# Local attention in two bursts a tile, not three, inside a fused attention, gated convolution and MLP kernel

## The chip, the core and the metric

The kernel runs on one core of one Trainium2 chip. The metric is the device time of one execution in microseconds (us), the median over several runs. TensorE is called PE below (PEld is its weight load), VectorE DVE, ScalarE ACT, GpSimd POOL, and SyncE SP.

## What is computed

Inputs are q, k, v of 4 batches, 8 heads, 768 positions and head size 64, with 8 memory keys and values for each head. All is float32. Attention is local, in chunks of 32 queries:

```
for c in range(nc):                      # 24 chunks of 32 queries
    k_full = concat(mem_k, k[c*32-16 : c*32+32+8])
    scores = (q_c @ k_full.T) / 8
    a = exp(scores - max(scores)); a = a / (sum(a) + 1e-9)
    out[c] = a @ v_full
x = out as [B, S, 512]
gate = sigmoid(causal 5-tap convolution of x, per channel)
x = (gate * (x @ w_val)) @ w_out
xn = (x - mean) / sqrt(var + 1e-6) * g_ln
result = x + relu(xn @ w_ch1) @ w_ch2     # 512 -> 2048 -> 512
```

## The kernel before

The 3072 positions are cut into NT = 8 tiles of 384, and each tile into SUB = 3 units of 128 queries; a unit is 4 chunks of all 8 heads, and there are 24 units, 0 to 23. The large products are taken in split form: each operand is a high and a low part of a 32-bit format, and `three` (L419 to L423) issues three matmuls for each pair of blocks.

The main loop (PE at L632) is the MLP of tile t, in NB = 16 steps s. In each step PE runs `up(t, s)`, 12 matmuls of 384 columns that make one block of 128 hidden rows in the PSUM banks z, and then `down(t, s - 1)`, 9 matmuls of 512 columns that add the block before it to the three accumulator banks. Between the two stands what belongs to tile n = t + 1: attention units, four blocks of `val` (x @ w_val, steps 6 to 9) and three of `project` (@ w_out, steps 11 to 13). At the last step `transpose_xn` (L563) turns the normalized rows, before the last two `down`s of the tile.

Which unit's attention comes at which step is set by four small tables of numbers, written out by hand (L51 to L71), and every engine walks the same tables in its own order of steps:

- `pv_at`: at this step PE runs `pv(U)` (L474), the product of the values and the transposed probabilities of unit U, into the bank m1. DVE then copies it to x_raw (`x_to_sbuf`, L872), ACT rounds it (`round_x`), POOL makes its low part (`x_lo_part`).
- `qk_at`: PE runs `qk(U)` (L425), the scores, into the first 256 columns of both banks of `scores`. DVE takes the maxima and subtracts them into probs (`maxes`, L822), ACT takes exp (`exps`).
- `inverses_at`: DVE sums and inverts (`inverses`, L844), POOL scales probs (`scale_probs`, L1028).
- `transposes_at`: DVE transposes the scaled probabilities into `probs_t` (`transpose_probs`, L855), in eight instructions for a unit, four for each pair of chunks. There is one buffer `probs_t`, so the transposes of a unit wait for the values of the unit before.

A burst here is a stretch in which PE runs `pv` and `qk` between two full-size matmuls. With b = 3(t + 1), tile t has three bursts: in steps 2, 5 and 10 for t = 0, and in steps 0, 3 and 10 after it. Each holds one `pv` and one `qk`. Units from 24 on do not exist, so tile 6 has two bursts, one with `pv` alone, and tile 7 has none: 19 bursts of `pv` and `qk` and one of `pv`.

A `pv` of the program is 16 matmul instructions, a `qk` 32; in the profile each counts double (32 and 64), since these operands are plain float32. `pv` uses 96 rows and 64 columns of the array, `qk` 64 rows and 32 columns, everything else 128 by 128.

SP loads the keys, queries and values of a unit two units ahead (`load_v`, `load_qk`, L315 to L329), in the iteration after the step that read the buffer, between the loads of `w2` (512 KB in each step, from a copy that the first tile writes to HBM). In tile 0 ACT and POOL also split the last blocks of w_ch1 and w_ch2 into their parts; `up` waits for the parts of w_ch1 in its steps 0, 4, 8 and 12, and POOL makes them at L1020.

## Time and profile before

| | us |
|---|---|
| median of 3 runs | 760.71 (760.45 to 760.81) |
| the profiled execution's own time | 760.15 |
| its span, first to last instruction | 758.4 |

| engine | busy us | share of the span |
|---|---|---|
| PE | 742.5 | 98% |
| PEld | 664.2 | 88% |
| DVE | 385.5 | 51% |
| ACT | 220.7 | 29% |
| POOL | 155.8 | 21% |

The chain of work that ended last is 93% PE. A busy PE is no proof of a full one: matmuls are pipelined, a record lasts until the result has left, and small ones overlap by many. What a matmul costs the kernel is therefore read from the distance between starts, not from its duration.

### The profile page before, as it was taken

The page shows a single profiled execution, that of the slowest core. Times are in us where ns is not written, and L with a number is a line of the kernel's source. Part 1 is how long each engine was busy: PE and PEld are TensorE (multiplying, and loading weights), DVE is VectorE, ACT ScalarE, POOL GpSimd, SP SyncE. Part 2 cuts the span into 40 slices and gives each one's busy share as a digit, 9 for nine tenths or more (in the row PEclk, how much of TensorE's full clock was granted, in tenths as well). Part 3 has the DMA queues.
Part 4 walks back from the last instruction along what each step waited for, and adds up shares of the span by engine and source line. Part 5 has one row for each costly group of instructions (what it writes and reads, how often), then busy time and mean ns, then how long its engine had stood idle before and what let it go on. Part 6 is the DMA issues. An engine that isn't in the chain of part 4 may idle for free.

```text
span 758.4 us, 14114 instructions
## 1 busy us (share of the span) xinstructions
PE 742.5 (98%) x5915; PEld 664.2 (88%) x5915; DVE 385.5 (51%) x780; ACT 220.7 (29%) x396; POOL 155.8 (21%) x147
## 2 busy tenths in 40 slices
PE   6979999999999999999999999999999999999998
PEld 4868998989889898888988899888998989989997
DVE  5865853666346654467435664355743655123112
ACT  3766452322212322123221231213221222112110
POOL 3758454211211112011120111101111111100000
PEclk8799999999999999999999999999999999999999
DMA  7846943564244622455242642435423432225341
GB/s 248 286 132 219 337 145 121 179 225 139 85 139 145 212 99 75 151 182 166 84 136 89 207 167 84 135 107 191 141 86 101 154 112 84 83 94 169 112 138 70
DMA packets 37870, 110.56 MB, mean 146 GB/s; under 512 B 4528, under 2 KB 4656, under 8 KB 37808
## 3 DMA queue, kind: packets, MB, share of 16 engines
q1 hardware_dynamic: 37808, 109.67, 43.9%
q8 instruction: 47, 0.77, 0.4%
q14 instruction: 15, 0.12, 0.1%
HBM read 94.97 MB, written 14.68 MB: 145 GB/s over the span
## 4 chain that ended last, share of the span: by engine, by line
PE 93%; DMA 3%; POOL 1%; issue 1%; DVE 1%; ACT 1%; SPq 0%; POOLq 0%; DVEq 0%; ACTq 0%
PE acc L421 12%; PE acc L423 12%; PE acc L422 12%; PE z L421 12%; PE z L423 11%; PE z L422 11%; PE m L421 5%; PE m L423 5%; PE m L422 5%; PE m L486 3%; PE scores L438 2%; PE scores L563 1%; DMA v<-in_v_first 1%; DMA k<-in_k_t 1%; DMA stage<-in_w_val 1%
## 5 line engine op out<-in xcount | busy, mean ns | idle before, releaser
L938 DVE SCALAR_TENSOR_TENSOR hid_lo<-z,hid_hi 128x384 fp32r<-128x384 f32 x128 | 71.3, 557 | 277.2 <-ACT hid_hi L739 277.0
L421 PE MATMUL z<-xt_hi,w_hi 128*128 128x384 f32 x512 | 173.5, 339 | 1.4 <-POOL w_lo L1020 0.7
L423 PE MATMUL z<-xt_hi,w_lo 128*128 128x384 f32 x512 | 172.3, 337 | 0.0
L422 PE MATMUL z<-xt_lo,w_hi 128*128 128x384 f32 x512 | 172.1, 336 | 0.0
L739 ACT ACTIVATE hid_hi<-z 128x384 fp32r<-128x384 f32 x128 | 62.8, 491 | 347.3 <-PE z L423 347.3
L421 PE MATMUL acc<-w,hid_hi 128*128 128x512 f32 x384 | 153.7, 400 | 2.3 <-issue 2.3
L423 PE MATMUL acc<-w,hid_lo 128*128 128x512 f32 x384 | 151.6, 395 | 0.0
L422 PE MATMUL acc<-w,hid_hi 128*128 128x512 f32 x384 | 151.3, 394 | 0.0
L421 PEld LDWEIGHTS z<-xt_hi,w_hi 128*128 128x128 f32 x512 | 96.2, 188 | 8.0 <-POOL w_lo L1020 1.2
L422 PEld LDWEIGHTS z<-xt_lo,w_hi 128*128 128x128 f32 x512 | 96.2, 188 | 5.3
L423 PEld LDWEIGHTS z<-xt_hi,w_lo 128*128 128x128 f32 x512 | 96.2, 188 | 0.0
L423 PEld LDWEIGHTS acc<-w,hid_lo 128*128 128x128 f32 x384 | 72.0, 187 | 17.4
L421 PEld LDWEIGHTS acc<-w,hid_hi 128*128 128x128 f32 x384 | 72.0, 188 | 16.4 <-issue 2.6
L422 PEld LDWEIGHTS acc<-w,hid_hi 128*128 128x128 f32 x384 | 72.1, 188 | 12.9
L904 DVE SCALAR_TENSOR_TENSOR gate_xn<-x_raw,conv,gate_xn 128x384 f32<-128x384 f32 x112 | 74.1, 662 | 3.0
L867 DVE STREAM_TRANSPOSE probs_t<-probs 32x256 f32<-32x256 f32 x160 | 69.5, 435 | 11.0 <-POOL probs L1033 8.8
L1046 POOL TENSOR_TENSOR h_lo<-gate_xn,h_hi 128x384 fp32r<-128x384 f32 x32 | 32.4, 1013 | 163.8 <-ACT h_hi L715 163.8
L1041 POOL TENSOR_TENSOR x_lo<-x_raw,x_hi 128x512 fp32r<-128x512 f32 x24 | 31.0, 1293 | 158.3 <-ACT x_hi L690 158.3
L1033 POOL TENSOR_TENSOR probs<-probs,row_inv 128x512 f32<-128x512 f32 x23 | 25.8, 1123 | 75.3 <-DVE row_inv L853 75.3
L715 ACT ACTIVATE h_hi<-gate_xn 128x384 fp32r<-128x384 f32 x32 | 16.8, 525 | 81.9 <-DVE gate_xn L910 81.9
L916 DVE BATCH_NORM_STATS2 stats<-y 128x6 f32<-128x512 f32 x23 | 16.0, 696 | 46.2 <-ACT y L728 46.2
L421 PE MATMUL m<-x_hi,wv_hi 128*128 128x384 f32 x116 | 39.2, 338 | 0.0
(138 smaller groups left out, 850.6 us busy)
## 6 DMA issues: line engine op xcount, KB each, us to landing
w<-w_kept SPq DMA_DIRECT2D x112, 512.0 KB, 3.3
k<-in_k_t SPq DMA_DIRECT2D x23, 384.0 KB, 5.5
w_kept<-w SPq DMA_DIRECT2D x16, 512.0 KB, 5.0
v<-in_v_w SPq DMA_DIRECT2D x20, 384.0 KB, 5.0
out_y<-y SPq DMA_DIRECT2D x24, 256.0 KB, 4.5
q<-in_q_t SPq DMA_DIRECT2D x23, 256.0 KB, 5.0
stage<-in_w SPq DMA_DIRECT2D x18, 256.0 KB, 4.6
y<-in_w SPq DMA_DIRECT2D x14, 256.0 KB, 4.1
```

Of the source, the lines that this page charges most:

```text
L421: pe.matmul(dst, sh, mh, start=first, stop=False)
L422: pe.matmul(dst, sh, ml, start=False, stop=False)
L423: return pe.matmul(dst, sl, mh, start=False, stop=last)
L486: last = pe.matmul(m1[part:part + D, col:col + 2 * CHUNK], v_of(U)[:, cp, h, :], probs_t[:, cp, h, :], start=True, stop=True)
L715: act.activation(h_hi[:, j, :], gate(j), ACT.Copy).then_inc(hhi_done, 1)
L739: act.activation(hid_hi[j % 2][:], z[:, j % 2, 0:TILE], ACT.Relu).then_inc(hidhi_done, 1)
L867: last = dve.transpose(probs_t[row:row + CHUNK, pair, :, col:col + CHUNK], probs_of(U)[c * CHUNK:(c + 1) * CHUNK, :, b * CHUNK:(b + 1) * C ...
L904: dve.scalar_tensor_tensor(conv_acc(n, j), x_raw[:, j, k:k + TILE], conv[:, j, k:k + 1], conv_acc(n, j), ALU.mult, ALU.add).then_inc(tap_d ...
L938: dve.scalar_tensor_tensor(hid_lo[j % 2][:], z[:, j % 2, 0:TILE], 0.0, hid_hi[j % 2][:].bitcast(F32), ALU.max, ALU.subtract).then_inc(hidl ...
L1033: pool.tensor_tensor(probs_of(U), probs_of(U), inv, ALU.mult).then_inc(norm_done, 1)
L1041: pool.tensor_tensor(x_lo[:, :, cols], x_raw[:, :, HALO + g * P:HALO + (g + 1) * P], x_hi[:, :, cols].bitcast(F32), ALU.subtract).then_inc ...
L1046: pool.tensor_tensor(h_lo[:, j, :], gate(j), h_hi[:, j, :].bitcast(F32), ALU.subtract).then_inc(hlo_done, 1)
```

## The change

The tables now put two units into a burst from tile 1 on: the values of units b + 1 and b + 2 and the scores of b + 3 in step 0, the values of b + 3 and the scores of b + 4 and b + 5 in step 10. Step 3 has none. In tile 0 the bursts stay in steps 2, 5 and 10, and the last takes the scores of one more unit. For the second unit in a burst there is now a place of its own: units U > 6 with U % 3 == 2 (`right`) keep their scores, and later their values' product, in the upper halves of the two banks `scores`. `probs_t` has two buffers. DVE reads the two banks only when both units' writes are done. The diff (blank lines left out):

```diff
--- before.py
+++ after.py
@@ -48,27 +48,28 @@
 def pv_at(t):
     b = SUB * (t + 1)
-    return {2: b + 1, 5: b + 2, 10: b + 3} if t == 0 else {0: b + 1, 3: b + 2, 10: b + 3}
+    return {2: [b + 1], 5: [b + 2], 10: [b + 3]} if t == 0 else {0: [b + 1, b + 2], 10: [b + 3]}
 def qk_at(t):
     b = SUB * (t + 1)
-    return {2: b + 2, 5: b + 3, 10: b + 4} if t == 0 else {0: b + 2, 3: b + 3, 10: b + 4}
+    return {2: [b + 2], 5: [b + 3], 10: [b + 4, b + 5]} if t == 0 else {0: [b + 3], 10: [b + 4, b + 5]}
 def inverses_at(t):
     b = SUB * (t + 1)
-    return {3: b + 2, 6: b + 3, 11: b + 4} if t == 0 else {1: b + 2, 4: b + 3, 11: b + 4}
+    return ({3: b + 2, 6: b + 3} if t == 0 else {1: b + 3}) | {11: b + 4, 12: b + 5}
 def transposes_at(t):
     b = SUB * (t + 1)
     both = (0, 1)
-    first = {0: (b + 1, both), 3: (b + 2, both)} if t == 0 else {1: (b + 2, both)}
-    return first | {8: (b + 3, (0,)), 9: (b + 3, (1,)), 13: (b + 4, (0,)), 14: (b + 4, (1,))}
+    first = {0: (b + 1, both), 3: (b + 2, both), 8: (b + 3, (0,)), 9: (b + 3, (1,))} if t == 0 else {2: (b + 3, both)}
+    return first | {12: (b + 4, (0,)), 13: (b + 4, (1,)), 14: (b + 5, both)}
 def conv_at(t):
@@ -125,7 +126,7 @@
         ks = [sb(f"k_{r}", [P, HH, 2 * PAIR]) for r in range(2)]
         vs = [sb(f"v_{r}", [P, 2 * H * D]) for r in range(2)]
         probs = [sb(f"probs_{r}", [P, H, WIN]) for r in range(2)]
-        probs_t = sb("probs_t", [PAIR, 2, H, 2 * CHUNK])
+        probs_t = [sb(f"probs_t_{r}", [PAIR, 2, H, 2 * CHUNK]) for r in range(2)]
         first_t = [sb(f"first_t_{r}", [P, DM]) for r in range(2)]
         row_max = sb("row_max", [P, 2, H])
         row_sum = sb("row_sum", [P, 2, H])
@@ -208,7 +209,21 @@
                 return m1[D * hp:D * (hp + 1), i * P:(i + 1) * P]
             return (scores if U == 1 else z)[D * (i % 2):D * (i % 2 + 1), hp, blocks]
+        def right(U):
+            return U > 2 * SUB and U % SUB == 2
+        def cols_of(U):
+            return slice(HH * WIN, H * WIN) if right(U) else slice(0, HH * WIN)
+        def pv_bank(U, i):
+            if right(U):
+                return scores[:, i // 2, HH * WIN + i % 2 * P:HH * WIN + (i % 2 + 1) * P]
+            return m1[:, i * P:(i + 1) * P]
         def x_source(U):
+            if right(U):
+                return scores[:, :, HH * WIN:].rearrange("p a (e n) -> p a e n", e=2)
             if U < SUB:
                 return (scores if U == 1 else z)[:, :, 0:2 * P].rearrange("p e (a n) -> p a e n", a=2)
             return m1[:, :].rearrange("p (a e n) -> p a e n", a=2, e=2)
@@ -402,10 +417,10 @@
                                 load_piece(w1_next)
                                 w1_next += 1
                     load_w2(NB * t + s + RING - 1)
-                    if s - 1 in pv_at(t):
-                        load_v(pv_at(t)[s - 1] + 2)
-                    if s - 1 in qk_at(t):
-                        load_qk(qk_at(t)[s - 1] + 2)
+                    for U in pv_at(t).get(s - 1, []):
+                        load_v(U + 2)
+                    for U in qk_at(t).get(s - 1, []):
+                        load_qk(U + 2)
                     if s == 0 and t > 0:
                         store(t - 1)
                 if t == 0:
@@ -430,13 +445,14 @@
                 if U == SUB:
                     pe.wait_ge(first_t_done, 2)
                 else:
-                    wait(pe, sub_done, U if U > 2 else U - 1)
+                    wait(pe, sub_done, U if U > 2 and not right(U) else U - 1)
+                base = cols_of(U).start
                 for hh in range(HH):
                     for c in range(CPU):
                         for half in range(2):
                             rows, keys = slice(half * D, (half + 1) * D), c // 2 * PAIR + c % 2 * CHUNK
                             last = pe.matmul(
-                                scores_of(U)[c * CHUNK:(c + 1) * CHUNK, half, hh * WIN:(hh + 1) * WIN],
+                                scores_of(U)[c * CHUNK:(c + 1) * CHUNK, half, base + hh * WIN:base + (hh + 1) * WIN],
                                 q_of(U)[rows, hh, c * CHUNK:(c + 1) * CHUNK], k_of(U)[rows, hh, keys:keys + WIN],
                                 start=True, stop=True)
                 last.then_inc(qk_done, 1)
@@ -477,14 +493,18 @@
                 n, g = divmod(U, SUB)
                 pe.wait_ge(v_in[home(U)], 16 * loads_at_home(U))
                 probs_read(pe, U)
-                pe.wait_ge(xraw_done, U)
+                if right(U):
+                    pe.wait_ge(sub_done, U + 1)
+                else:
+                    pe.wait_ge(xraw_done, U)
                 if g == 0:
                     pe.wait_ge(h_done, KB * n)
                 for cp in range(2):
                     for h in range(H):
-                        part, col = D * (h % 2), P * (h // 2) + 2 * CHUNK * cp
-                        last = pe.matmul(m1[part:part + D, col:col + 2 * CHUNK], v_of(U)[:, cp, h, :],
-                                         probs_t[:, cp, h, :], start=True, stop=True)
+                        part, col = D * (h % 2), 2 * CHUNK * cp
+                        last = pe.matmul(pv_bank(U, h // 2)[part:part + D, col:col + 2 * CHUNK], v_of(U)[:, cp, h, :],
+                                         probs_t[U % 2][:, cp, h, :], start=True, stop=True)
                 last.then_inc(pv_done, 1)
             def val_first():
@@ -633,10 +653,10 @@
                 n = t + 1
                 for s in range(NB):
                     up(t, s)
-                    if s in pv_at(t):
-                        pv(pv_at(t)[s])
-                    if s in qk_at(t):
-                        qk(qk_at(t)[s])
+                    for U in pv_at(t).get(s, []):
+                        pv(U)
+                    for U in qk_at(t).get(s, []):
+                        qk(U)
                     if n < NT:
                         if s in val_at(t):
                             val(n, val_at(t)[s])
@@ -790,13 +810,13 @@
                         for _ in range(W1_AT.get(s, 0)):
                             split_hi(w1_next)
                             w1_next += 1
-                    if s in pv_at(t):
-                        round_x(pv_at(t)[s])
+                    for U in pv_at(t).get(s, []):
+                        round_x(U)
                     if n < NT and s == taps_at(t):
                         for j in range(KB):
                             first_tap(n, j)
-                    if s in qk_at(t):
-                        exps(qk_at(t)[s])
+                    for U in qk_at(t).get(s, []):
+                        exps(U)
                     if n == NT:
                         continue
                     if s in sigmoid_at(t):
@@ -822,9 +842,10 @@
             def maxes(U):
                 if U >= UNITS:
                     return
-                dve.wait_ge(qk_done, U + 1)
+                dve.wait_ge(qk_done, U + 2 if right(U + 1) else U + 1)
                 dst = scores_of(U)
-                by_head = dst[:, :, 0:HH * WIN].rearrange("p a (h k) -> p a h k", k=WIN)
+                by_head = dst[:, :, cols_of(U)].rearrange("p a (h k) -> p a h k", k=WIN)
                 if U % (2 * SUB) == 0:
                     dve.memset(by_head[0:CHUNK, :, :, 0:LEFT], MASKED).then_inc(mask_done, 1)
@@ -857,14 +878,14 @@
                     return
                 if pair == 0:
                     dve.wait_ge(norm_done, U + 1)
-                    dve.wait_ge(pv_done, U)
+                    dve.wait_ge(pv_done, U - 1)
                     if U == FIRST:
-                        dve.wait_ge(zero_done, 1)
+                        dve.wait_ge(zero_done, 2)
                 for odd in range(2):
                     c = 2 * pair + odd
                     for b in range(2):
                         row, col = CHUNK * (odd + b), CHUNK * odd
-                        last = dve.transpose(probs_t[row:row + CHUNK, pair, :, col:col + CHUNK],
+                        last = dve.transpose(probs_t[U % 2][row:row + CHUNK, pair, :, col:col + CHUNK],
                                              probs_of(U)[c * CHUNK:(c + 1) * CHUNK, :, b * CHUNK:(b + 1) * CHUNK])
                 if pair == 1:
                     last.then_inc(pt_done, 1)
@@ -874,6 +895,9 @@
                     return
                 g = U % SUB
                 dve.wait_ge(pv_done, U + 1)
+                if right(U):
+                    dve.wait_ge(qk_done, min(U + 2, UNITS))
                 if U >= SUB:
                     dve.wait_ge(xlo_done, U - SUB + 1)
@@ -980,10 +1004,10 @@
                 n = t + 1
                 for s in range(NB):
                     relu_lo(t, s)
-                    if s in pv_at(t):
-                        x_to_sbuf(pv_at(t)[s])
-                    if s in qk_at(t):
-                        maxes(qk_at(t)[s])
+                    for U in pv_at(t).get(s, []):
+                        x_to_sbuf(U)
+                    for U in qk_at(t).get(s, []):
+                        maxes(U)
                     if s in inverses_at(t):
                         inverses(inverses_at(t)[s])
                     if n < NT and s in project_at(t):
@@ -1009,7 +1033,8 @@
         @block.gpsimd
         def _(pool):
-            pool.memset(probs_t[:], 0.0).then_inc(zero_done, 1)
+            for r in range(2):
+                pool.memset(probs_t[r][:], 0.0).then_inc(zero_done, 1)
             pool.wait_ge(init_done, 1)
             def split_lo(n):
@@ -1079,8 +1104,8 @@
                 for s in range(NB):
                     if t == 0:
                         split_w2_lo(s)
-                    if s in pv_at(t):
-                        x_lo_part(pv_at(t)[s])
+                    for U in pv_at(t).get(s, []):
+                        x_lo_part(U)
                     if s in inverses_at(t):
                         scale_probs(inverses_at(t)[s])
                     if t == 0:
```

How the tables move PE's instructions in tile 1, where the units 7 and 8 were apart. PE before, at the end of `up(1, 0)`, in step 0 (values of unit 7, scores of unit 8):

```order
L422 MATMUL z<-xt_lo,w_hi 128x384
L423 MATMUL z<-xt_hi,w_lo 128x384
L486 MATMUL m<-probs_t,v 64x64 [waits xraw_done,pt_done,v_in_1]
L486 MATMUL m<-probs_t,v 64x64 x15
L438 MATMUL scores<-k,q 32x64 [waits sub_done,qk_in_0]
L438 MATMUL scores<-k,q 32x64 x31
L421 MATMUL z<-xt_hi,w_hi 128x384
```

The next burst stood three steps on, between `up(1, 3)` and `down(1, 2)`. PE of the change, at the same place:

```order
L437 MATMUL z<-xt_lo,w_hi 128x384
L438 MATMUL z<-xt_hi,w_lo 128x384
L506 MATMUL m<-probs_t,v 64x64 [waits xraw_done,pt_done,v_in_1]
L506 MATMUL m<-probs_t,v 64x64 x15
L506 MATMUL scores<-probs_t,v 64x64 [waits sub_done,pt_done,v_in_0]
L506 MATMUL scores<-probs_t,v 64x64 x15
L454 MATMUL scores<-k,q 32x64 [waits sub_done,qk_in_1]
L454 MATMUL scores<-k,q 32x64 x31
L436 MATMUL z<-xt_hi,w_hi 128x384
```

The values of unit 8 came forward from step 3, and the scores of unit 8 have gone into tile 0, where the burst of step 10 now reads (PE of the change):

```order
L438 MATMUL z<-xt_hi,w_lo 128x384
L506 MATMUL m<-probs_t,v 64x64 [waits xraw_done,h_done,pt_done,v_in_0]
L506 MATMUL m<-probs_t,v 64x64 x15
L454 MATMUL scores<-k,q 32x64 [waits sub_done,qk_in_1]
L454 MATMUL scores<-k,q 32x64 x31
L454 MATMUL scores<-k,q 32x64 [waits sub_done,qk_in_0]
L454 MATMUL scores<-k,q 32x64 x31
L436 MATMUL acc<-w_1,hid_hi 128x512 [waits w2_lo_done,hidlo_done]
```

Before, the second group of `qk` was not there. DVE at the end of a tile, steps 14 and 15 of tile 1, before (hid_lo is the low part of a hidden block, which `down` waits for; xt_lo is what `up` of the next tile waits for):

```order
L938 SCALAR_TENSOR_TENSOR hid_lo<-z,hid_hi 128x384 [waits hidhi_done]
L927 TENSOR_SCALAR gate_xn<-y,mean_var,rstd 128x512 [waits rstd_done]
L867 STREAM_TRANSPOSE probs_t<-probs 32x8x32 x4
L938 SCALAR_TENSOR_TENSOR hid_lo<-z,hid_hi 128x384 [waits hidhi_done]
L933 TENSOR_TENSOR xt_lo<-m,xt_hi 128x4x128 [waits xthi_done]
L933 TENSOR_TENSOR xt_lo<-scores,xt_hi 128x4x128 [waits xthi_done] x2
```

DVE of the change, at the same place:

```order
L962 SCALAR_TENSOR_TENSOR hid_lo<-z,hid_hi 128x384 [waits hidhi_done]
L951 TENSOR_SCALAR gate_xn<-y,mean_var,rstd 128x512 [waits rstd_done]
L888 STREAM_TRANSPOSE probs_t<-probs 32x8x32 [waits pv_done,norm_done]
L888 STREAM_TRANSPOSE probs_t<-probs 32x8x32 x7
L962 SCALAR_TENSOR_TENSOR hid_lo<-z,hid_hi 128x384 [waits hidhi_done]
L957 TENSOR_TENSOR xt_lo<-m,xt_hi 128x4x128 [waits xthi_done]
L957 TENSOR_TENSOR xt_lo<-scores,xt_hi 128x4x128 [waits xthi_done] x2
```

Ahead of the last hid_lo of the tile stand eight transposes where four stood; the four that were there have moved one step earlier.

## Rows read from the trace of the kernel before

**Rows 1.** The page: engines' busy time, share of the span, instructions

```profile
PE 742.5 (98%) x5915; PEld 664.2 (88%) x5915; DVE 385.5 (51%) x780; ACT 220.7 (29%) x396; POOL 155.8 (21%) x147
```

**Rows 2.** Waits of the whole span: us in total, times, longest (PEld before a burst)

```profile
PEld m L486 <- issue: 5.0, 20, 0.2
```

**Rows 3.** Timeline of PE, tile 2, step 3: start us, us, instruction

```profile
249.90 0.34 PE L422 MATMUL z<-xt_lo,w_hi 128*128 128x384 f32 x1
250.07 0.34 PE L423 MATMUL z<-xt_hi,w_lo 128*128 128x384 f32 x1
250.34 1.15 PE L486 MATMUL m<-probs_t,v 96*64 96x64 f32 x32
251.42 0.86 PE L438 MATMUL scores<-k,q 64*32 64x64 f32 x64
252.21 0.51 PE L421 MATMUL acc<-w,hid_hi 128*128 128x512 f32 x1
252.55 0.39 PE L422 MATMUL acc<-w,hid_hi 128*128 128x512 f32 x1
252.78 0.39 PE L423 MATMUL acc<-w,hid_lo 128*128 128x512 f32 x1
```

**Rows 4.** Line L486 and line L438, all of the span: duration ns min/median/max

```profile
L486 PE MATMUL m<-probs_t,v x640: 222/222/271, 60.7 to 615.6; 96*64 96x64 f32 x160
...
L438 PE MATMUL scores<-k,q x1344: 212/216/313, 5.0 to 603.9; 64*32 64x64 f32 x192
```

**Rows 5.** Timeline of PE, tile 6, the burst of one pv alone

```profile
614.66 1.15 PE L486 MATMUL m<-probs_t,v 96*64 96x64 f32 x32
615.74 0.50 PE L421 MATMUL acc<-w,hid_hi 128*128 128x512 f32 x1
616.08 0.39 PE L422 MATMUL acc<-w,hid_hi 128*128 128x512 f32 x1
```

**Rows 6.** Timeline of PE cut at 251.70: the qk of rows 3, begun by then

```profile
251.42 0.48 PE L438 MATMUL scores<-k,q 64*32 64x64 f32 x33
```

**Rows 7.** Timeline of PE: a qk in the stretch with the clock at 0.50

```profile
21.89 1.18 PE L438 MATMUL acc<-k,q 64*32 64x64 f32 x64
```

**Rows 8.** Timeline of PE, DVE and POOL, tile 0, steps 11 and 12

```profile
117.73 0.39 PE L423 MATMUL acc<-w,hid_lo 128*128 128x512 f32 x1
118.84 0.45 PE L421 MATMUL z<-xt_hi,w_hi 128*128 128x384 f32 x1 [0.73 <-POOL w_lo L1020]
...
115.04 1.16 DVE L850 TENSOR_SCALAR row_sum<-row_sum 128x8 f32<-128x8 f32 x1
...
114.88 1.29 POOL L1025 TENSOR_TENSOR w<-stage,w 128x512 fp32r<-128x512 f32 x1
116.52 1.04 POOL L1033 TENSOR_TENSOR probs<-probs,row_inv 128x512 f32<-128x512 f32 x1 [0.34 <-DVE row_inv L853]
117.52 1.27 POOL L1020 TENSOR_TENSOR w_lo<-y,w_hi 128x512 fp32r<-128x512 f32 x1
```

**Rows 9.** Timeline of DVE and PE, end of tiles 0 and 2, step 2 of tile 3

```profile
137.77 1.78 DVE L867 STREAM_TRANSPOSE probs_t<-probs 32x256 f32<-32x256 f32 x4
...
142.45 0.40 PE L421 MATMUL acc<-w,hid_hi 128*128 128x512 f32 x1
...
318.81 1.79 DVE L867 STREAM_TRANSPOSE probs_t<-probs 32x256 f32<-32x256 f32 x4
321.93 0.56 DVE L938 SCALAR_TENSOR_TENSOR hid_lo<-z,hid_hi 128x384 fp32r<-128x384 f32 x1 [1.34 <-ACT hid_hi L739]
...
324.61 0.40 PE L421 MATMUL acc<-w,hid_hi 128*128 128x512 f32 x1
...
336.45 3.58 DVE L867 STREAM_TRANSPOSE probs_t<-probs 32x256 f32<-32x256 f32 x8 [1.16 <-POOL probs L1033]
```

**Rows 10.** Table by stretch: us, PE, PEld, DVE, ACT, POOL busy, PEclk, DMA share, GB/s

```profile
14.00:24.00 10.00, 6.98 (x200) 5.91 (x200) 5.39 (x9) 5.19 (x10) 6.47 (x6) 0.50 0.85 295
45.20:49.60 4.40, 2.89 (x81) 2.05 (x77) 3.70 (x10) 2.28 (x4) 0.78 (x1) 1.00 0.65 230
```

## The prediction, made before the changed kernel ran

> **What bounds the kernel now.** I read the page first: PE has a record open in 98% of the span, the others in 51% or less [rows 1]. Then PE's waits: from the second step of the main loop on there is one for another engine, 0.73 us for POOL in tile 0 [rows 8]; the only one that recurs is PEld's 0.25 us ahead of a `pv`, 20 times, once for each burst, with no engine as its releaser [rows 2]. So the time is the sum of the distances between PE's matmul starts, and another engine matters only if it becomes late. The change does not alter the number of matmuls. It can only win what a burst costs beside its own matmuls, so I read one in PE's timeline, start by start [rows 3].
>
> **What a burst costs.** Full-size matmuls start 0.17 us apart in `up` (249.90, 250.07) and 0.23 apart in `down` (252.55, 252.78). From the last `up` ahead of the burst (250.07) to the second `down` behind it (252.55) are 2.48 us; without the burst it would be 0.17 + 0.23. It takes 2.08 us [rows 3].
> - `pv`: 32 records. The last start is the group's end less one duration, 250.34 + 1.15 - 0.22 = 251.27, so 31 spacings in 0.93 us, 0.030 each, 0.96 for 32 [rows 3, 4].
> - `qk`: 64 records, the last start is 251.42 + 0.86 - 0.22 = 252.06, 0.010 each, 0.65 for 64 [rows 3, 4].
> - What is left, 2.08 - 0.96 - 0.65 = **0.47 us**, is the price of changing shapes: 0.10 from `up` to `pv` (0.27 for 0.17), 0.12 from `pv` to `qk` (251.27 to 251.42, less a spacing), 0.14 from `qk` to `down` (252.06 to 252.21, less a spacing), and 0.11 at the first `down`, whose follower starts 0.34 later, not 0.23 [rows 3].
> The burst of one `pv` has the same first part and the same 0.34 at its end [rows 5].
>
> **Bursts removed.** Before there are 19 bursts of `pv` and `qk` and one of `pv`. After: three in tile 0, two in each of the tiles 1 to 5, one of two `pv`s in tile 6, 14 in all, 13 of them with a change from `pv` to `qk`. All four parts of the 0.47 fall away six times: 6 x 0.47 = **2.8 us gained**.
>
> **What the joints cost.** Six times `pv` now follows `pv` and six times `qk` follows `qk`. The trace has neither without a wait between.
> - `pv` behind `pv`: same shape, own waits signalled long before (below). I take nothing; it can't gain; the bound above is the 0.12 that `pv` to `qk` costs.
> - `qk` behind `qk`: the first 32 of a `qk` start in 0.28 us, as 33 records had begun when I cut the timeline at 251.70 [rows 6]; the other 31 need 0.36 until 252.06, 0.012 each. So PE has some 32 ready when a burst comes, and then goes by the pace at which instructions arrive. The second `qk` finds none ready: 64 x 0.012 = 0.77, for 0.65. Bound below: nothing extra. Bound above: a `qk` at the lower clock, 0.50, starts its last at 21.89 + 1.18 - 0.31 = 22.76, 0.014 each, 0.88 [rows 4, 7, 10], 0.23 extra. I take 0.12, the row at this clock: 6 x 0.12 = **0.7 us lost** (0 to 1.4). The Trainium skill (TensorE: Matmul & The Clock Gate, the part on the architectural detail of the array) gives TensorE a queue of 64 instructions, which is 32 matmuls with their weight loads; the trace agrees with the 33 begun by 251.70. By that rule the second `qk` has an empty queue and the sum is the one below; with the pace of a whole `qk` kept, it would be 0.7 us better.
> - For a joint's own switch I take nothing, up to 0.12 each, 12 x 0.12 = 1.4 lost at most. The Trainium skill (TensorEngine Tiling (Array Packing), key properties) says that changing the tiling mode, "not just tile", drains the engine. By it a joint of equal shapes is free.
>
> **The gap in tile 0.** `up(0, 12)` waits for POOL's last part of w_ch1: starts 117.73 and 118.84, 1.11 for 0.23, so 0.88 us lost [rows 8]. The `qk` of unit 8 now stands before it, in step 10, and delays PE by about 0.7. POOL's part comes behind its scaling of unit 7, and that behind DVE's sums, which follow the hid_lo of step 11 and so PE. By rows 8, with PE 0.7 later: the split of w_ch2 moves from 114.88 to about 115.1 (it was held up by POOL itself, now by ACT) and ends near 116.4; DVE's small instruction, stretched to 1.16 beside it, ends there too; then the inverse, the scaling (1.04) and the last part (1.27) end near 119.1, and PE goes on at 119.1 for 118.84. So of the 0.7 that PE brings along, 0.4 disappears in the gap: **0.4 us gained** (0 to 0.9).
>
> **What is hidden, and by what.**
> - DVE, step 14: eight transposes ahead of the tile's last hid_lo, 3.58 us as in step 2 of tile 3, where four took 1.78 [rows 9]. Tile 0: 137.77 + 3.58 = 141.35, hid_lo (0.56) to 141.9, and the `down` that needs it starts at 142.45: 0.5 us to spare. Tile 2: 318.81 + 3.58 + 0.56 = 322.95 against 324.61: 1.7 to spare [rows 9]. Behind it stands xt_lo, three instructions, for an `up` that starts nine spacings of 0.23, 2.1 us, after that `down`; they would have to take more than 2.1 together to be late where hid_lo is not.
> - DVE, steps 0 and 10: the copy of the second unit, or the first maxima, waits until PE has finished the burst, and hid_lo of the next step is queued behind it, with ACT's exps as well. The burst's end and that hid_lo are a whole `up` apart, 2.1 us, and PE uses it only a `down` and an `up` later. Nothing.
> - SP: behind step 0 it now issues two values and one set of keys and queries, behind step 10 one and two (384 KB each for v and k, 256 for q: 1.4 and 1.7 MB, for 1.0). The `w2` loads queued behind have three steps, over 12 us, to land. Nothing.
> - POOL's second memset of `probs_t` lies in the first microseconds, with nothing to do behind it until the first scaling. Nothing.
>
> **Sum.** -2.8 + 0.7 - 0.4 = -2.5 us. The profiled execution took 760.15, so 757.65 for it; it lay 0.56 under the median of the runs, 760.71, which gives **758.2**. A measurement can tell 0.2% from no change, 1.5 us, so faster begins below 759.2. The case's own bounds: best -2.8 - 0.9 = -3.7 (757.0), worst -2.8 + 1.4 + 1.4 = 0 (760.7).
>
> **Rivals.**
> 1. *The price belongs to each unit, not to the burst.* Each `pv` or `qk` begins with two to four waits on semaphores, and what I call a change of shape may be these. For it: the 0.12 between `pv` and `qk` comes where both change. Against: leaving a burst costs 0.25 where the `down` has just as few waits as any other. Then each joint costs 0.12: -2.8 + 1.4 + 0.7 = -0.7, 760.0, no difference that can be told. The same comes out if a wait inside the burst is not yet signalled.
> 2. *DVE late at the end of a tile (slower).* Place: the eight transposes ahead of the last hid_lo, tiles 0 to 5. It decides once DVE is over 0.5 us later than reckoned in tile 0 and 1.7 in the others; beyond that each us costs six. For it: DVE instructions stretch beside POOL, 1.16 us in tile 0 [rows 8]. Against: transposes of four took 1.78 and 1.79 with POOL at work in tile 0 and idle in tile 2 [rows 9]. At 2.5 us too late: 2.0 + 5 x 0.8 = +6.0, less 2.5: 764.2.
> 3. *The clock falls.* The longer bursts, 2.08 + 0.77 or 0.96, some 3 us, use only a part of the array. For it: the clock stood at 0.50 in a stretch of small matmuls and waits, 14 to 24 us. Against: in 45.2 to 49.6 PE was busy 2.89 of 4.40 us, with transposes and one `qk` alone, and the clock stayed at 1.00 [rows 10]. At half the clock a stretch like that of 10 us loses 5; eleven long bursts, 55 us: 813.
> That the change does not do what it says is excluded by the order of PE's instructions, which has the units side by side.
>
> **Chances.** Forecast 0.77; rival 1 0.15; rival 2 0.06; rival 3 0.02. Of the forecast 0.05 lies within 0.2%, where joints and pace reach their bounds together. Faster: 0.72. Same: 0.05 + 0.15 = 0.20. Slower: 0.08. The range takes the forecast's best end and goes up to rival 1 and most of the forecast's worst end: 757.0 to 760.6; rivals 2 and 3 are left out.
>
> **What would show it.** 14 bursts; each of those with two `qk`s some 0.77 us longer than one of rows 3, each with two `pv`s 0.96 longer; the same 0.27 ahead and 0.34 behind. The gap at `up(0, 12)` 0.5, not 0.88. No PE wait for DVE in tiles 1 to 6; the tiles 1 to 5 each 0.35 us shorter, tile 0 longer by 0.4 (it has the `qk` of unit 8, 0.77, and loses 0.4 of the gap), tile 6 shorter by 1.1 (a burst and a `qk` less). Wrong would be: a gap over 0.1 us at a joint (rival 1), a PE wait for hid_lo at the end of a tile (rival 2), a second stretch of the clock at 0.50 (rival 3).

## The result, and the profile after

| | before | changed |
|---|---|---|
| median, us | 760.71 (759.98 to 761.30, 5 runs) | 756.98 (755.60 to 759.89, 5 runs) |
| ratio | | 0.995, 95% interval 0.9932 to 0.9969 |
| the profiled execution's own time | 760.15 | 757.58 |
| its span | 758.4 | 755.8 |

The change is faster by 3.7 us where 2.5 were forecast, and the time lies 0.02 us below the forecast range of 757.0 to 760.6. The profiled execution shows only 2.6 us less than the one before. Why becomes plain when the span is cut where the transposes of the normalized rows start, which stand ahead of the last two `down`s in each tile (times in us from the timeline of PE):

| stretch | before, until | length | changed, until | length | difference |
|---|---|---|---|---|---|
| until the first `up` | 49.51 | 49.51 | 50.63 | 50.63 | +1.12 |
| tile 0 | 139.05 | 89.54 | 140.30 | 89.67 | +0.13 |
| tile 1 | 230.13 | 91.08 | 230.84 | 90.54 | -0.54 |
| tile 2 | 321.21 | 91.08 | 321.38 | 90.54 | -0.54 |
| tiles 3 to 5 | 594.45 | 273.24 | 593.05 | 271.67 | -1.57 |
| tile 6 | 682.64 | 88.19 | 680.08 | 87.03 | -1.16 |
| to the last matmul | 754.70 | 72.06 | 752.14 | 72.06 | 0.00 |

From the first `up` to the last matmul, the loop from here on, it is 705.19 before and 701.51 after: 3.68 us less. The first 50 us were 1.12 longer; what they do in other executions is shown below.

The page of the changed kernel, its span and the busy times (as rows 1 before), and its waits (as rows 2):

```profile
span 755.8 us, 14115 instructions
...
PE 739.2 (98%) x5915; PEld 664.1 (88%) x5915; DVE 381.1 (50%) x780; ACT 220.8 (29%) x396; POOL 155.3 (21%) x148
...
PEld m L506 <- issue: 3.5, 14, 0.2
```

The same 5915 matmuls, and 14 bursts for 20. PE's timeline of the changed kernel in tile 2, first the burst of step 0, then that of step 10 (start us, us, instruction):

```profile
238.26 0.34 PE L438 MATMUL z<-xt_hi,w_lo 128*128 128x384 f32 x1
238.53 1.15 PE L506 MATMUL m<-probs_t,v 96*64 96x64 f32 x32
239.51 1.10 PE L506 MATMUL scores<-probs_t,v 96*64 96x64 f32 x32
240.54 0.86 PE L454 MATMUL scores<-k,q 64*32 64x64 f32 x64
241.33 0.45 PE L436 MATMUL z<-xt_hi,w_hi 128*128 128x384 f32 x1
241.61 0.34 PE L437 MATMUL z<-xt_lo,w_hi 128*128 128x384 f32 x1
...
289.39 0.34 PE L438 MATMUL z<-xt_hi,w_lo 128*128 128x384 f32 x1
289.65 1.15 PE L506 MATMUL m<-probs_t,v 96*64 96x64 f32 x32
290.74 1.51 PE L454 MATMUL scores<-k,q 64*32 64x64 f32 x128
292.17 0.50 PE L436 MATMUL acc<-w,hid_hi 128*128 128x512 f32 x1
292.51 0.39 PE L437 MATMUL acc<-w,hid_hi 128*128 128x512 f32 x1
292.74 0.40 PE L438 MATMUL acc<-w,hid_lo 128*128 128x512 f32 x1
```

The entrance is the same 0.26 to 0.27, and the first `down` behind `qk` is followed after the same 0.34. The two `pv`s take 240.54 - 238.53 = 2.01, where one took 1.08 [rows 3]: the second costs 0.93 and the joint nothing. The two `qk`s take 292.17 - 290.74 = 1.43, where one took 0.79: the second costs **0.64**, as much as the first one's own 0.65. It was forecast at 0.77. The same timeline cut at 291.01, 291.38 and 291.68 shows how many of the 128 had begun by then:

```profile
290.74 0.48 PE L454 MATMUL scores<-k,q 64*32 64x64 f32 x33
...
290.74 0.86 PE L454 MATMUL scores<-k,q 64*32 64x64 f32 x64
...
290.74 1.16 PE L454 MATMUL scores<-k,q 64*32 64x64 f32 x96
```

The first `qk` needs 0.27 us for its first 32 records and 0.39 for the others, the second 0.30 and 0.35. The joint itself, from record 64 to record 65, takes 0.02.

The gap ahead of `up(0, 12)`, and DVE at the end of tile 2 (as rows 8 and 9), in the changed kernel's timeline:

```profile
115.55 0.56 DVE L962 SCALAR_TENSOR_TENSOR hid_lo<-z,hid_hi 128x384 fp32r<-128x384 f32 x1 [2.17 <-ACT hid_hi L759]
...
117.76 1.04 POOL L1058 TENSOR_TENSOR probs<-probs,row_inv 128x512 f32<-128x512 f32 x1 [0.34 <-DVE row_inv L874]
118.76 1.29 POOL L1045 TENSOR_TENSOR w_lo<-y,w_hi 128x512 fp32r<-128x512 f32 x1
...
120.10 0.45 PE L436 MATMUL z<-xt_hi,w_hi 128*128 128x384 f32 x1 [0.29 <-POOL w_lo L1045]
...
318.86 3.57 DVE L888 STREAM_TRANSPOSE probs_t<-probs 32x256 f32<-32x256 f32 x8
322.46 0.56 DVE L962 SCALAR_TENSOR_TENSOR hid_lo<-z,hid_hi 128x384 fp32r<-128x384 f32 x1
...
324.78 0.40 PE L436 MATMUL acc<-w,hid_hi 128*128 128x512 f32 x1
```

PE's wait for POOL is 0.29, for 0.73 [rows 8]. At the end of the tile hid_lo is there at 323.02 for a `down` at 324.78, 1.8 us early; 1.7 was reckoned. In tile 0, the tightest place, it is there at 142.51 + 0.56 = 143.07 for a `down` at 143.70, 0.6 early for 0.5.

### The profile page after: what moved, and what is told of

Same layout as the page of the kernel before. It is cut to its first block, busy times and chain, and to the rows that moved or that the text cites. A ratio compares the mean times of both kernels' runs of the same rounds, so it can differ in the third digit from the quotient of the medians.

```text
span 755.8 us, 14115 instructions
## 1 busy us (share of the span) xinstructions
PE 739.2 (98%) x5915; PEld 664.1 (88%) x5915; DVE 381.1 (50%) x780; ACT 220.8 (29%) x396; POOL 155.3 (21%) x148
## 4 chain that ended last, share of the span: by engine, by line
PE 94%; DMA 3%; DVE 1%; ACT 1%; issue 1%; POOL 1%; SPq 0%; DVEq 0%; POOLq 0%
PE acc L436 12%; PE acc L438 12%; PE acc L437 12%; PE z L436 12%; PE z L438 12%; PE z L437 12%; PE m L436 5%; PE m L438 5%; PE m L437 5%; PE m L506 2%; PE scores L454 2%; DMA v<-in_v_first 1%; PE scores L583 1%; PE scores L506 1%; DMA k<-in_k_t 1%
## 5 line engine op out<-in xcount | busy, mean ns | idle before, releaser
L438 PE MATMUL z<-xt_hi,w_lo 128*128 128x384 f32 x512 | 172.3, 336 | 0.0
L438 PE MATMUL acc<-w,hid_lo 128*128 128x512 f32 x384 | 151.6, 395 | 0.0
L438 PEld LDWEIGHTS z<-xt_hi,w_lo 128*128 128x128 f32 x512 | 96.2, 188 | 0.0
L438 PEld LDWEIGHTS acc<-w,hid_lo 128*128 128x128 f32 x384 | 72.0, 187 | 17.2
L928 DVE SCALAR_TENSOR_TENSOR gate_xn<-x_raw,conv,gate_xn 128x384 f32<-128x384 f32 x112 | 70.8, 632 | 3.0
L438 PE MATMUL m<-x_hi,wv_lo 128*128 128x384 f32 x116 | 39.2, 338 | 0.0
L437 PE MATMUL m<-x_lo,wv_hi 128*128 128x384 f32 x116 | 38.9, 336 | 0.0
```

The costliest lines, as they stand in the source:

```text
L437: pe.matmul(dst, sh, ml, start=False, stop=False)
L438: return pe.matmul(dst, sl, mh, start=False, stop=last)
L928: dve.scalar_tensor_tensor(conv_acc(n, j), x_raw[:, j, k:k + TILE], conv[:, j, k:k + 1], conv_acc(n, j), ALU.mult, ALU.add).then_inc(tap_d ...
```

## The experiments

Each ran in rounds against the kernel before, and the ratio is taken against the runs of before in the same rounds. Their median moved: 760.71 with the result, then 761.23, 761.12, 760.81 and 761.74. So a ratio here is not the row's median over 760.71. The loops are each kernel's profiled execution, tile lengths as in the table above.

| kernel | median, us | ratio (95% interval) | loop, us | tile 2, us | tile 0, us |
|---|---|---|---|---|---|
| before | 760.71 | | 705.19 | 91.08 | 89.54 |
| changed | 756.98 | 0.995 (0.9932 to 0.9969) | 701.51 | 90.54 | 89.67 |
| the change again | 757.16 | 0.9947 (0.9927 to 0.9967) | 702.95 | 90.55 | 91.11 |
| old order, new storage | 760.59 | 0.9999 (0.9986 to 1.0012) | 706.31 | 91.01 | 91.00 |
| joined from tile 4 | 759.48 | 0.9979 (0.9965 to 0.9994) | 703.41 | 91.01 | 89.49 |
| second qk apart | 761.15 | 1.000 (0.9988 to 1.0013) | 704.39 | 90.86 | 91.00 |
| change, w_ch1 first | 757.30 | 0.9946 (0.9932 to 0.9961) | 700.99 | 90.55 | 89.13 |
| before, w_ch1 first | 760.09 | 0.999 (0.9977 to 1.0002) | 703.88 | 91.04 | 88.47 |
| up between pv and qk | 760.49 | 0.9993 (0.9979 to 1.0007) | 703.67 | 90.76 | 90.80 |
| qk between halves of pv | 759.46 | 0.9971 (0.9958 to 0.9984) | 703.26 | 90.84 | 89.97 |
| ten idle matmuls | 757.33 | 0.9954 (0.9938 to 0.997) | 702.25 | 90.57 | 89.68 |
| change, both exchanges | 759.87 | 0.9977 (0.996 to 0.9994) | 705.03 | 90.57 | 93.14 |
| before, both exchanges | 762.64 | 1.0021 (1.0003 to 1.0039) | 703.05 | 91.07 | 87.48 |
| change, both, again | 756.43 | 0.994 (0.9908 to 0.9972) | 703.96 | 90.55 | 92.04 |

Tile 2, in the middle, is the instrument here: it repeats within 0.07 us between builds with the same order of PE's matmuls, while whole runs of one kernel scatter over 3 us and more.

**The change again.** The same kernel once more.

> The changed kernel once more, to see how much of a difference between two executions lies in the first 50 us. In the profiled executions the main loop's first matmul came at 49.51 us before and at 50.63 after, 1.12 later, while the loop itself was 3.7 us shorter. Theory A (the start scatters with the arrival of the first transfers, whatever the kernel): the start lies anywhere between 49 and 52, and the loop from there to the end is the same as in the changed kernel's first profile, 705.2 us, within 0.1. Theory B (the second memset or the new buffer's place costs 1.1 us at the start): the start is again at 50.6. Time against before: -3 to -4 us.

The 705.2 in it is a slip, the loop of before; the changed kernel's is 701.5. The loop started at 49.78, not at 50.6, which is theory A for the start. But the loop was 1.44 us longer than the 701.51, all in tile 0, which theory A had excluded. The table by stretch of this execution (us, PE, PEld, DVE, ACT, POOL busy, PEclk, DMA share, GB/s) shows where:

```profile
53.90:56.50 2.60, 0.31 (x2) 0.00 (x0) 1.84 (x5) 2.60 (x5) 2.32 (x3) 0.96 0.00 0
56.50:59.70 3.20, 3.15 (x8) 2.50 (x9) 2.82 (x7) 1.89 (x4) 3.20 (x3) 0.50 0.20 53
59.70:62.90 3.20, 3.20 (x33) 2.86 (x33) 0.00 (x0) 1.79 (x4) 2.47 (x3) 1.00 0.76 254
```

Ahead of `down(0, 0)` PE waits for POOL's part of w_ch2, 2.7 us from start to start, in the kernel before and in the change alike, and here the clock came out of that wait at 0.50. PE ran eight matmuls in the 3.2 us behind it, where the first profile had 15 in as long a stretch.

**Old order, new storage.** The tables of before in the changed kernel; the waits on the second unit's scores go back to what they were.

```diff
-                    wait(pe, sub_done, U if U > 2 and not right(U) else U - 1)
+                    wait(pe, sub_done, U if U > 2 else U - 1)
 ...
-                dve.wait_ge(qk_done, U + 2 if right(U + 1) else U + 1)
+                dve.wait_ge(qk_done, U + 1)
```

> The storage of the change (halves of the two score banks, two buffers for the transposed probabilities, two memsets) with the tables of before: three bursts a tile. Theory (all of the gain is in the order): a time within 0.5 us of before, 20 bursts, each tile 91.08 us as before. Rival (the storage itself is worth something, a values' product in two banks, or a longer wait): a tile differs from 91.08 by over 0.1 us. Rival on the start: main loop begins at 50.6 as in the change.

There are 20 bursts, tiles of 91.01, and no difference in time. So the storage alone brings nothing that can be told: the tiles 1 to 5 of the kernel before already lie between 91.01 and 91.08 in the two builds below in which only POOL's order in tile 0 differs. The loop began at 50.99, and its clock too fell for 3.4 us behind the wait of `down(0, 0)`, which makes tile 0 91.00.

**Joined from tile 4 on.** The tables choose by tile: three bursts in the tiles 0 to 3, the scores of unit 17 added in tile 3. The upper halves of the banks are used only from that unit on; the second `probs_t` stays. One of the four tables:

```diff
+JOIN = 4
 ...
+    return {0: [b + 1], 3: [b + 2], 10: [b + 3]} if t < JOIN else {0: [b + 1, b + 2], 10: [b + 3]}
```

> The bursts are joined only from tile 4 on (tile 3 takes the scores of one more unit), so three bursts fall away, not six. Theory (each removed burst is worth the same, 0.53 us as the two traces show: 0.47 of shape changes and 0.06 of smaller things at the joints): the loop is 1.6 us shorter than before; tiles 1 and 2 are 91.08 us, tiles 4 and 5 90.54, the gap ahead of up(0, 12) stays at 1.12. Rival (part of the gain is one thing that happens once, such as the gap in tile 0 and what follows from it): more than 1.6, or tiles 1 and 2 change too.

The loop is 1.78 us shorter. The tiles 1 and 2 are 91.01, tile 3 is 91.68 (a `qk` more, +0.67), the tiles 4 and 5 are 90.58 and 90.54, and tile 6 is 87.03. The gap ahead of `up(0, 12)` is 1.15, as before the change (1.12). Half of the bursts bring half of the gain; what exceeds the 1.6 expected is no more than the 0.07 a tile between builds.

**The second qk apart.**

```diff
-                    for U in qk_at(t).get(s, []):
+                    units = qk_at(t).get(s, [])
+                    for U in units[:1]:
                         qk(U)
 ...
                         down(t, s - 1)
+                    for U in units[1:]:
+                        qk(U)
```

> The changed kernel, but the second qk of step 10 stands behind down(t, 9), as a burst of its own, in the tiles 0 to 5: the same units, the same waits, six bursts more. Theory (the price belongs to the change of shapes): entering 0.10 and leaving 0.25 are paid six times more, +2.1 us against the change. Rival 1 of the prediction (the price belongs to each unit and its waits): no more than 0.3 us against the change.

PE's timeline of that kernel, tile 2:

```profile
294.06 0.39 PE L438 MATMUL acc<-w,hid_lo 128*128 128x512 f32 x1
294.38 0.86 PE L454 MATMUL scores<-k,q 64*32 64x64 f32 x64
295.17 0.44 PE L436 MATMUL z<-xt_hi,w_hi 128*128 128x384 f32 x1
295.45 0.34 PE L437 MATMUL z<-xt_lo,w_hi 128*128 128x384 f32 x1
```

PE takes 0.32 for 0.23 into this burst, 0.79 in it for the 0.64 that the `qk` costs in the joint, and 0.28 for 0.17 out of it: 0.09 + 0.15 + 0.11 = 0.35. The tiles 1 to 5 are each 0.31 longer than the change's (90.86 for 90.55). Rival 1 allowed 0.3 us in all; it falls. Tile 0 is 1.3 longer: DVE's maxima of unit 7 wait for both `qk`s, so all behind them came later, and the gap ahead of `up(0, 12)` was 1.68 for 0.68.

**Full-size matmuls between pv and qk.** `up` is cut before its last three matmuls.

```diff
-                    up(t, s)
+                    cut = s == 10 and t < NT - 2
+                    up(t, s, 0 if cut else None)
                     for U in pv_at(t).get(s, []):
                         pv(U)
+                    if cut:
+                        up(t, s, 1)
```

> The changed kernel, with the last three matmuls of up(t, 10) between pv and the first qk, in the tiles 0 to 5: no unit, no instruction and no wait more, but a return to full-size matmuls between the two. Theory (change of shapes): pv to up 0.23, up to qk 0.10, less the 0.12 of pv to qk, so 0.21 for each of six, +1.3 us against the change. Rival 1 of the prediction (waits of the units): within 0.3 us of the change.

Tiles 1 to 5 are 90.73 to 90.80, 0.2 longer than the change's, as reckoned (0.21), with no unit, instruction or wait more. This is the cleanest of the tests: the price is paid for going from full-size to small matmuls and back. Tile 0 is 1.1 longer, mostly at the gap (1.59 for 0.68), since hid_hi of step 10 came 1.3 us later: it starts 58.8 us after the first `up`, for 57.5.

What no run varies is that `pv` and `qk` differ from `up` and `down` in two things, in shape and in type: they are plain float32, the full-size ones the 32-bit format of the split. The loop has one other plain float32 group, the full-size transposes between `up` and `down`. PE's timeline of the change, end of tile 2:

```profile
321.21 0.34 PE L438 MATMUL z<-xt_hi,w_lo 128*128 128x384 f32 x1
321.38 0.60 PE L583 MATMUL m<-ident,gate_xn 128*128 128x128 f32 x4
321.82 1.04 PE L583 MATMUL scores<-ident,gate_xn 128*128 128x128 f32 x8
322.61 0.48 PE L436 MATMUL acc<-w,hid_hi 128*128 128x512 f32 x1
322.93 0.39 PE L437 MATMUL acc<-w,hid_hi 128*128 128x512 f32 x1
```

By the same sum as for a burst, 322.93 - 321.21 - 0.17 - 0.23 leaves 1.32 for 12 transposes that start 0.11 apart, so going in and out costs about nothing, where a burst costs 0.35. That, and the 0.12 between `pv` and `qk`, which are of one type, speak for the shape; full-size plain float32 matmuls that are not transposes were not tried.

**qk between the halves of pv.**

```diff
                 for cp in range(2):
+                    if cp == 1 and between is not None:
+                        qk(between)
 ...
```

> The changed kernel, with the first qk of step 10 between the two halves of pv, in the tiles 0 to 5: pv half, qk, pv half, qk. Two more changes between the two small shapes, none to or from full size. Theory: 12 changes of 0.12, +1.4 us against the change. Rival (only leaving or entering the full size costs; the 0.12 between pv and qk was a wait): within 0.3 us of the change. It also tells whether the second qk keeps its pace of 0.010 us a matmul when a pv stands ahead of it, or gains.

PE's timeline of that kernel, tile 2:

```profile
289.95 0.69 PE L508 MATMUL m<-probs_t,v 96*64 96x64 f32 x16
290.56 0.86 PE L454 MATMUL scores<-k,q 64*32 64x64 f32 x64
291.35 0.69 PE L508 MATMUL m<-probs_t,v 96*64 96x64 f32 x16
291.97 0.86 PE L454 MATMUL scores<-k,q 64*32 64x64 f32 x64
292.75 0.50 PE L436 MATMUL acc<-w,hid_hi 128*128 128x512 f32 x1
```

A tile is 0.29 longer for two more changes, 0.15 each (0.12 reckoned). The two `qk`s take 0.79 and 0.78 until the next shape begins, behind 16 `pv` records each, as one did behind 32: how many `pv` stand ahead of a `qk` makes no difference to its length.

**POOL's last part of w_ch1 ahead of its scaling**, in step 11 of tile 0, in the changed kernel and in the one before.

```diff
+                    late = t == 0 and s == 11
-                    if s in inverses_at(t):
+                    if s in inverses_at(t) and not late:
                         scale_probs(inverses_at(t)[s])
                     if t == 0:
                         for _ in range(W1_AT.get(s, 0)):
                             split_lo(w1_next)
                             w1_next += 1
+                    if late:
+                        scale_probs(inverses_at(t)[s])
```

> The changed kernel, with one order of POOL's altered: in step 11 of tile 0 the last part of w_ch1 is made ahead of the scaling of unit 7, not behind it. Theory (what is left of the gap ahead of up(0, 12), 0.68 us for 0.23, is that chain through DVE's inverse and POOL's scaling): the gap goes, 0.4 to 0.45 us gained against the change. Rival (ACT's split or POOL's part of w_ch2 is as late): the gap stays within 0.1 of 0.68.

> The same exchange of POOL's two pieces in the kernel before. Theory: the gap of 1.12 us ahead of up(0, 12) becomes 0.23 or a little more, 0.8 to 0.9 us gained in the loop. With it the prediction's term of 0.4 for the gap would be nothing but this chain, which the change shortened by the way. Rival: ACT or the split of w_ch2 ends last, and a gap of 0.5 or more stays.

In both the gap is gone: the two starts are 118.56 and 118.79 in the first, 119.42 and 119.65 in the second. Tile 0 is 0.54 shorter in the changed kernel, 1.07 in the one before, a little more than the gaps of 0.45 and 0.89. So the change's 0.44 at this place was the chain through DVE's inverse and POOL's scaling, as reckoned. In whole runs 757.30 is not to be told from 756.98 and 757.16.

**Ten idle matmuls ahead of down(0, 0).**

```diff
+                    if t == 0 and s == 1:
+                        pe.wait_ge(xraw_done, SUB + 1)
+                        keep_busy(10)
```

> The changed kernel, with ten matmuls whose result nobody reads (512 columns, 0.21 us each, 2.1 us) ahead of down(0, 0), where PE sits idle 2.3 us in tile 0 in every execution. In two of ten profiled executions (the change once more, and the old order with the new storage) the clock stood at 0.50 for 3.4 us behind that idle time, and tile 0 was 1.4 us longer; in eight it stayed at 1.00. Theory (the idle time is what lets the clock fall, and this is part of the scatter of the runs): the profile has no such stretch, the loop is 701.5 as in the change's first profile, and the timed runs scatter less than the change's 755.5 to 759.3. Rival (the scatter comes from the start alone): the runs scatter as before.

The loop has no stretch at 0.50, but that was so in eight of ten profiles without the ten matmuls. They start 0.23 us apart, not 0.21. The six runs lay between 755.95 and 758.71, the six of the change again between 755.45 and 759.25: this is inconclusive. The loop was 702.25, with 0.5 us more in tile 3 than elsewhere: in the middle of a `down` of that tile two matmuls start 0.76 apart, not 0.23 (382.57 and 383.33).

**Both exchanges of POOL's work**, that of step 11 and the first part of w_ch2 ahead of the scaling of unit 4.

```diff
             x_lo_part(3)
+            split_w2_lo(0)
             scale_probs(4)
 ...
-                    if t == 0:
+                    if t == 0 and s > 0:
                         split_w2_lo(s)
```

> The changed kernel with two pieces of POOL's work in tile 0 put ahead of a scaling: the last part of w_ch1 in step 11 (as in the run before of this kind), and the first part of w_ch2, which down(0, 0) waits for, ahead of the scaling of unit 4. POOL's scaling took 1.04 us there. Theory: 0.5 us from the first, 1.0 us or a little more from the second (the pv of unit 4 may then wait 0.2 us for its transposes): loop 700.0 to 700.2, about 1.5 us less than the change. Rival: DVE's transposes, now later, hold pv back by as much, loop 701.0.

> The same two exchanges in the kernel before, three bursts a tile. It takes tile 0's gaps out of the comparison: between this kernel and the last one only the bursts and the qk of unit 8, which the gap no longer takes up, are left. Theory: six bursts at 0.53 each, 3.1 to 3.3 us between the two loops (703.2 to 703.4 here), tiles 1 to 5 at 91.0. Rival (there is more in the change than bursts and gap): over 3.7 between the two.

> The kernel with both exchanges of POOL's work once more. Its first profile had PE stand still for 3.56 us in the middle of down(0, 1), at a matmul that waits for no semaphore, and then at half the clock for 3.4 us; its 12 timed runs lay between 755.5 and 761.8. Theory (a chance delay in the supply of PE's instructions, which the earlier start of the loop's second step makes likelier but not certain): the profile has no such stop or has it elsewhere, and a time near 755.5 goes with a profile without it. Rival (a fixed conflict at that place): the stop is again there, of the same length.

The wait of `down(0, 0)` fell by 1.3 us (1.39 from start to start, for 2.65), `pv` of unit 4 waited 0.25, all as thought, and still both profiles of the changed kernel with these edits have a longer tile 0. PE's timeline of the second of them, and the first one's by stretch:

```profile
62.46 0.39 PE L438 MATMUL acc<-w,hid_lo 128*128 128x512 f32 x1
64.90 0.62 PE L436 MATMUL acc<-w,hid_hi 128*128 128x512 f32 x1 [2.05 <-issue]
65.32 0.63 PE L437 MATMUL acc<-w,hid_hi 128*128 128x512 f32 x1
```

```profile
64.90:68.10 3.20, 0.08 (x1) 0.00 (x0) 1.50 (x3) 1.92 (x4) 2.90 (x3) 1.00 0.79 230
68.10:71.70 3.60, 3.55 (x11) 3.26 (x12) 0.00 (x0) 0.00 (x0) 0.66 (x1) 0.53 0.84 274
```

PE stops between the sixth and the seventh of the nine matmuls of `down(0, 1)`, 3.56 us from start to start in one execution and 2.44 in the other, at a matmul without a wait in the code, and behind it the clock stood at 0.50 for 3.4 us. My theory of a stop at a chance place falls; the rival, a fixed place with the same length, holds for the place alone.

The traces have a clue that PE's instructions come late there. Besides the kernel's own transfers there is a queue named `instruction`, with 47 packets in every execution. In each of the two with the stop a single one begins between 55 us and 70 us, at 65.95 and at 62.48 (here the second, DMA from 62.4 to 63.4):

```profile
q8 instruction: 1, 0.02, 5.5%
```

It lasts 0.96 and 0.89 us, and PE goes on 1.2 and 1.5 us after its end. Counted from the first `up`, it begins at 14.6 and 13.3 us. In eleven of the twelve other executions a packet begins 6.3 to 10.5 us after the first `up` (in that of the ten idle matmuls, which has more instructions, at 2.8), and none has the stop. The short stop of that kernel in tile 3 ends 1.3 us after a packet too (380.78 to 382.03), though in the change's profile a packet at the same place (381.79 to 383.17) comes without a stop. Whose instructions a packet holds, and why these two began late, the traces do not tell, so late instructions are a likely cause and not a shown one.

The same exchanges in the kernel before show no such stop in the one profile, a tile 0 of 87.48 as reckoned, and yet 762.64 in the median of runs from 758.24 to 766.63. Outside tile 0 the two kernels differ by 615.57 - 611.89 = 3.68 us, of which 0.65 is the `qk` of unit 8, gone to tile 0. That leaves 3.0 us for six bursts, 0.5 each; 3.1 to 3.3 were expected. The repeat, 756.43, has an interval of 0.9908 to 0.9972 and can't be told from the change. No version was shown to beat the change.

## Why the prediction was off

- **What a burst costs:** right. 0.47 us for each, forecast from one burst's starts, stood up when a burst was put back (0.31 and 0.35 for a `qk` alone), when full-size matmuls were put in between (0.2), and when half of the bursts were joined. The rule of the Trainium skill (TensorEngine Tiling (Array Packing), key properties), that a change of the mode drains the engine and a change of tile alone does not, held for the joints: 0.93 and 0.64 for units that cost 0.96 and 0.65 by themselves.
- **The term that failed: "6 x 0.12 = 0.7 us lost", the second `qk`.** It measured nothing: 0.64 for 0.65. I had read 33 records begun in the first 0.28 us [rows 6] as a stock of ready instructions and the other 31, at 0.012, as the true pace. But my cut at 251.70 lay just ahead of a single pause. The timeline of before, cut at 251.74 and then at 251.75:

```profile
251.42 0.48 PE L438 MATMUL scores<-k,q 64*32 64x64 f32 x33
...
251.42 0.54 PE L438 MATMUL scores<-k,q 64*32 64x64 f32 x34
```

The 34th record starts only then, 0.06 behind the 33rd, and the last 30 spacings take 0.32 us, 0.011 each. Both halves of the second `qk` have a pace near the mean (0.30 and 0.35). The mean over the whole group, 0.010, was the price. Why the first `qk` pauses in its middle stays open. The queue of 64 instructions that the Trainium skill names (TensorE: Matmul & The Clock Gate, architectural detail of the array) fitted the 33 by number; that a thing fits the count did not make it the limit of the pace, and no run here shows a `qk` slowed by it.
- **`pv` behind `pv`,** taken at nothing, gained 0.03 each, 0.2 in all: my 0.96 for a `pv` held the slow first pair, paid once a burst.
- **The gap in tile 0:** right in size (0.44 for 0.4) and in its chain.
- **Hidden work:** right; DVE's margin at the tile's end measured 1.8 for 1.7 and in tile 0 0.6 for 0.5, and rival 2 did not come.
- **The clock (rival 3):** the sign that I had named for it, a second stretch at 0.50, did come in the repeat. But it stands behind a wait of PE in tile 0 and not behind a joined burst, and the old order had it too. My list of PE's waits had left that wait out, the 2.7 us ahead of `down(0, 0)`; it is in both kernels and takes no part in the difference.
- **Rival 1's sum** left out the 0.4 of the gap: with it, it is -1.1 us and 759.6, not 760.0.
- **The sum.** 6 x 0.47 = 2.83, gap 0.44, joints of `pv` 0.16 make 3.43; the loop gained 3.68. The last 0.25 is of the size of the 0.07 a tile by which builds with the same order differ: a tile of the change is 0.54 shorter than one of before, but 0.47 shorter than one of the old order in the new storage.
- **The range.** Its lower end was the case's own best, -3.7, and the case came true at its best. It had no room for what whole runs scatter by, which five runs of the change show to be over 4 us (755.60 to 759.89). Three runs within 0.4 us had looked like a finer measure than they were. That the median missed the range, and by 0.02, is chance: the same kernel's next six runs have 757.16, inside it. That the gain was forecast 1.2 us too small is not chance; 0.7 of it is the second `qk`.

## What to carry to other kernels

Where TensorE bounds and its matmuls change shape, price the changes by the distances between starts, 0.1 in, 0.25 out and 0.12 to 0.15 between two small shapes here, and put equal shapes side by side; half banks and a second buffer are enough to make that legal. For a group that doubles take its mean over the whole of it, unless a trace shows a second one behind the first. And where a gain is less than the runs scatter, compare the same inner tile of two profiles, which repeated to 0.07 us here unless a stop fell into it (0.5 us once), and keep the first 50 us and the first tile apart.

## What the runs showed of the hardware that I had not expected

- Behind the wait of 2.7 us ahead of `down(0, 0)` TensorE's clock fell to 1.2 GHz (0.50) in two of ten profiled executions, for 3.4 us, and stayed at 2.4 in the other eight; the fall costs 1.4 to 1.5 us. Behind the stops of 2.4 and 3.6 us it fell both times.
- The loop begins between 49.2 and 51.8 us in 14 profiled executions. The first stretch at half the clock lasted 13.7 us in five of them and 17.1 in nine; the five began the loop at 49.2 to 49.6, the nine at 49.8 to 51.8. The change's first profile was of the second kind, that of before of the first; the 1.12 us between them go with that, though the nine alone spread over 2 us, so the rest of the scatter has another cause.
- PE can stop in the middle of a run of matmuls with no wait in the code: for 2.4 and 3.6 us at the same matmul in two executions of one kernel, for 0.5 us once elsewhere. In all three it went on 1.2 to 1.5 us after a packet of the queue `instruction` had ended, and in the two long ones that packet had begun late; the cause is likely, not shown.
